# Attention's values, scores and transposes in one place of the first network's even steps

## What was changed

In the even steps 4 to 14 and 20 to 30 (`JOINT`, 12 steps), the scores of j + 1 and the transposes of j move from ahead of the first product to behind it, and the values of pair j - 1 (`JOINT_O`), which stood ahead of the odd first product of the step before, follow them. These values are written to bank 5, the bank of the odd first product, so they wait for `g_ready` of step n - 1, and the odd first product n + 1 waits for their `x_lo_done`. ScalarE takes their x_hi behind g_hi of n - 1 and copies the transposed probabilities behind it; VectorE takes x_lo inside the even argument and the masks behind it. The other steps stay as they were.

```diff
+    JOINT = [n for n in range(4, MIX, 2) if n not in (C, C + LAG1)]
+    JOINT_O = [FIRST + n // 2 - 1 for n in JOINT]
@@ def o_bank(j):
+            if j in JOINT_O:
+                return ps[:, 5, 0:NB * QB].rearrange("r (u c) -> r u c", u=2)
@@ def scores(j):
-                    pe.wait_ge(x_lo_done, j - 1)
+                    pe.wait_ge(x_lo_done, j - 2 if j - 2 in JOINT_O else j - 1)
@@ def transpose_probs(j):
-                if j == PAIRS - 1:
-                    pe.wait_ge(x_lo_done, j)
@@ def weigh_values(j):
-                if j > FIRST:
+                if j in JOINT_O:
+                    pe.wait_ge(g_ready, 2 * (j + 1 - FIRST))
+                elif j > FIRST:
                     pe.wait_ge(masked, NB * min(j + 2, PAIRS))
@@ def first_product(n):
+                if n - 1 in JOINT:
+                    pe.wait_ge(x_lo_done, FIRST + n // 2)
+            def scores_and_transposes(j):
+                if j + 1 < PAIRS:
+                    scores(j + 1)
+                transpose_probs(j)
+
             def ahead_of_first(n):
                 j = FIRST + n // 2
-                if 0 < n < MIX and n % 2 == 0:
-                    if j + 1 < PAIRS:
-                        scores(j + 1)
-                    transpose_probs(j)
-                if 1 < n < MIX and n % 2 == 1:
+                if 0 < n < MIX and n % 2 == 0 and n not in JOINT:
+                    scores_and_transposes(j)
+                if 1 < n < MIX and n % 2 == 1 and j not in JOINT_O:
                     weigh_values(j)
+
+            def behind_first(n):
+                if n in JOINT:
+                    scores_and_transposes(FIRST + n // 2)
+                    weigh_values(FIRST + n // 2 - 1)
 
                 if n >= 2 and not opens_tile(behind - 1):
                     first_product(n)
+                behind_first(n)
@@ ScalarE:
-                if FIRST < j < PAIRS - 1:
+                if FIRST < j < PAIRS - 1 and 2 * (j - FIRST) not in JOINT:
                     act.wait_ge(masked, NB * (j + 2))
                 if 1 < n < MIX and n % 2 == 1:
-                    x_hi_part(j)
+                    if j not in JOINT_O:
+                        x_hi_part(j)
-                if 0 < n < MIX and n % 2 == 0:
+                if 0 < n < MIX and n % 2 == 0 and n not in JOINT:
                     copy_probs_t(j)
                 if n >= 1:
                     g_hi_part(n - 1)
+                if n in JOINT:
+                    x_hi_part(j - 1)
+                    copy_probs_t(j)
@@ VectorE, mask_scores(j):
+                if 2 * (j - 1 - FIRST) in JOINT:
+                    dve.wait_ge(pt_sb, j)
@@ VectorE, reduce_argument(n), ahead of the clamp:
+                if n in JOINT:
+                    x_lo_part(FIRST + n // 2 - 1)
@@ VectorE, step n:
-                if 0 < n < MIX and n % 2 == 0 and j + 1 < PAIRS:
+                if 0 < n < MIX and n % 2 == 0 and j + 1 < PAIRS and n not in JOINT:
                     mask_scores(j + 1)
                 if n >= 1 and not tile_ends(n - 1, LAG1):
                     g_cos(n - 1)
-                if 1 < n < MIX and n % 2 == 1:
+                if 1 < n < MIX and n % 2 == 1 and j not in JOINT_O:
                     x_lo_part(j)
                 reduce_argument(n)
+                if n in JOINT and j + 1 < PAIRS:
+                    mask_scores(j + 1)
```

## What the kernel has to compute

```python
k_sum = k.reshape(B, H, nb, block, D).max(axis=3)      # block 32
v_sum = v.reshape(B, H, nb, block, D).mean(axis=3)
scores_all = concat(masked scale * q @ k.T, scale * q @ k_sum.T + log(block))
a = softmax(scores_all)
x = a @ concat(v, v_sum)                # B, H, S, D = 2, 8, 768, 64
h = x @ w_in;   x = (h * cos(h)) @ w_out          # first network
h = x @ w_in2;  out = (h * tanh(softplus(h))) @ w_out2   # second network
```

## Baseline

| what | value |
|---|---|
| time, median of 3 | 602.07 us |
| profiled execution: its time, its span | 600.83 us, 598.8 us |
| granted TensorE clock, mean | 0.999 |
| TensorE busy | 589.1 us (98%), 3312 matmuls |
| VectorE busy | 474.7 us (79%) |
| ScalarE busy | 318.5 us (53%) |
| GpSimd busy | 259.3 us (43%) |
| chain that ended last | PE 88%, DVE 6% |
| 12 large matmuls of a second product in the chain, from 205.91 us | 2.77 us |
| L1038 clamp, L927 Sin, L1022 times h, at 209.36, 209.82 and 210.79 us | 0.43, 0.72 and 0.69 us |
| L848 x_hi and L1011 x_lo of a pair, at 216.02 and 216.62 us | 0.38 and 0.42 us |

### One profiled run, no edit

How to read it: one execution, slowest core, us unless ns; L and a number is a source line. 1 busy time by engine, 2 the same in 40 slices (tenths; PEclk the granted TensorE clock), 3 DMA queues, 4 the chain that set the end, 5 groups by cost and what they waited for, 6 DMA issues and landing times.

```text
span 598.8 us, 9017 instructions
## 1 busy us (share of the span) xinstructions
PE 589.1 (98%) x3312; PEld 471.8 (79%) x3312; DVE 474.7 (79%) x844; ACT 318.5 (53%) x628; POOL 259.3 (43%) x236
## 2 busy tenths in 40 slices
PE   7899999999999999999999999999999999999997
PEld 6677777777777778888887878888888888888885
DVE  6988888888866766778888799999976677767675
ACT  5955666556666562434333755545644444644452
POOL 5778877762322212367676335443222212212210
PEclk9999999999999999999999999999999999999999
DMA  8999413111121000223222100000100000100001
GB/s 272 315 332 315 122 47 102 52 50 39 39 55 40 18 1 18 54 88 107 75 101 88 36 0 1 1 1 1 71 0 1 0 2 1 70 1 1 1 1 70
DMA packets 29179, 38.72 MB, mean 65 GB/s; under 512 B 10832, under 2 KB 15696, under 8 KB 29136
## 3 DMA queue, kind: packets, MB, share of 16 engines
q1 hardware_dynamic: 29136, 38.15, 21.0%
HBM read 34.21 MB, written 3.15 MB: 62 GB/s over the span
## 4 chain that ended last, share of the span: by engine, by line
PE 88%; DVE 6%; DMA 1%; ACT 1%; issue 1%; SPq 1%; POOL 1%; DVEq 0%
PE ps L722 41%; PE ps L682 14%; PE ps L684 14%; PE ps L683 14%; PE ps L659 2%; PE ps L641 2%; DVE probs L1006 2%; DMA v_rows<-v_dram 1%; PE ps L621 1%; DVE arg L1030 1%; DVE turns L1027 1%; DVE arg L1036 1%; DVE probs L995 1%; DVE arg L1038 1%; SPq L316 0%
## 5 line engine op out<-in xcount | busy, mean ns | idle before, releaser
L682 PE MATMUL ps<-x_hi,win_hi 128*128 128x512 f32 x384 | 153.4, 399 | 0.0
L684 PE MATMUL ps<-x_hi,win_lo 128*128 128x512 f32 x384 | 150.4, 392 | 0.0
L683 PE MATMUL ps<-x_lo,win_hi 128*128 128x512 f32 x384 | 150.1, 391 | 0.0
L509 POOL TENSOR_TENSOR g_lo<-g_raw,g_hi 128x512 fp32r<-128x512 f32 x45 | 64.4, 1430 | 171.9 <-ACT g_hi L868 168.6
L505 POOL TENSOR_TENSOR g_lo<-arg,g_hi 128x512 fp32r<-128x512 f32 x48 | 69.6, 1450 | 93.5 <-ACT g_hi L865 93.5
L927 ACT ACTIVATE arg<-arg,bias_halfpi 128x512 f32<-128x512 f32 x48 | 34.8, 725 | 124.7 <-DVE arg L1038 124.7
L684 PEld LDWEIGHTS ps<-x_hi,win_lo 128*128 128x128 f32 x384 | 72.1, 188 | 16.2
L682 PEld LDWEIGHTS ps<-x_hi,win_hi 128*128 128x128 f32 x384 | 72.1, 188 | 16.0 <-issue 0.2
L683 PEld LDWEIGHTS ps<-x_lo,win_hi 128*128 128x128 f32 x384 | 72.2, 188 | 15.0
L722 PE MATMUL ps<-g_hi,wout_hi 128*128 128x512 f32 x192 | 75.7, 394 | 0.0
L722 PE MATMUL ps<-g_hi,wout_lo 128*128 128x512 f32 x192 | 75.4, 393 | 0.0
(11 more groups left out here) (98 smaller groups left out, 981.6 us busy)
## 6 DMA issues: line engine op xcount, KB each, us to landing
win_raw<-w_in_dram SPq DMA_DIRECT2D x32, 256.0 KB, 2.8
wout_raw<-w_out_dram SPq DMA_DIRECT2D x32, 256.0 KB, 3.5
v_rows<-v_dram SPq DMA_DIRECT2D x4, 768.0 KB, 8.6
keys_ring<-kw_dram SPq DMA_DIRECT2D x16, 192.0 KB, 3.2
v_ring<-vw_dram SPq DMA_DIRECT2D x16, 192.0 KB
out_dram<-result SPq DMA_DIRECT2D x12, 256.0 KB, 2.2
k_t<-k_dram SPq DMA_DIRECT2D x7, 400.0 KB, 9.4
q_ring<-q_dram SPq DMA_DIRECT2D x16, 128.0 KB, 3.5
```

What stands on the lines that cost most here:

```text
L509: nc.gpsimd.tensor_tensor(g2_lo[n % 3][:], g_raw[n % 2][:], g2_hi[n % 3][:].bitcast(F32), ALU.subtract).then_inc(g_lo_done, 1)
L682: nc.tensor.matmul(dst, win_hi[c][:, k, :], x_hi[t][k][:], start=(k == 0), stop=False)
L683: nc.tensor.matmul(dst, win_hi[c][:, k, :], x_lo[t][k][:], start=False, stop=False)
L684: last = nc.tensor.matmul(dst, win_lo[c][:, k, :], x_hi[t][k][:], start=False, stop=(k == KD - 1))
```

## Timing with the edit

New time over old: 1.0034, so close to no change.

The changed kernel took 603.86 us (median of 13 runs, 602.25 to 605.88), the kernel before 601.88 us beside it (13 runs, 599.58 to 603.46): ratio 1.0034, interval 1.0022 to 1.0046, so 2.0 us slower. The forecast was 598.2 us, with 595.5 to 601.5 as its range.

The account below looks back on a forecast made before the run. The prediction took TensorE, busy 98% of the span, as the bound. Savings of 2.4 us in returns and 1.6 us in waits, 4.0 us together with no lasting new wait, gave 598.2 us, range 595.5 to 601.5 us.

Parts of the forecast that it names:

- 2.4 us of switching: TensorE, joined scores, transposes and values: one return of 0.20 us from a small burst saved in each of 12 pairs.
- 1.6 us of waits: TensorE, transposes moved 2.7 us later: their 1.9 us of waits for normalised probabilities should mostly go, about 1.6 us.
- new waits at nothing: Values and later scores in the new order: no lasting new wait expected.
- the shadow of the second product: x_hi and x_lo of the values, 0.38 and 0.42 us, hidden under a second product of 2.77 us.
- the room that the later scores took from them: Scores come 2.7 us later, but exponentials started 6 us behind their masks before, so no lasting wait.
- the slack of 1.3 us: Values' bank, odd step: free after about 5.4 us, TensorE busy 6.7 us meanwhile, about 1.3 us spare.
- The 6.7 us: TensorE's work before the values: second product 2.77, first product 2.74, scores with transposes 1.15 us.
- The 5.4 us: Odd argument's start to cosine times h: 3.38 us, then clamp 0.43, Sin 0.72, multiply 0.69 and hand-overs.
- The strongest counter-case that the prediction named: VectorE stalls for x_lo in the even argument, bank free 1 us late per pair: about 610 us; slower-outcome chance 0.12.

## Looking back

### Why the prediction was wrong

A joint step is one of the 12 even steps (4 to 14 and 20 to 30) in which scores, transposes and values now stand together behind the first product. The prediction added up two gains, 2.4 us of switching and 1.6 us of waits, and put new waits at nothing; the kernel became 2.0 us slower.

**What held.** TensorE is the limit, and the matmuls cost what they had cost: two steps without a new wait took 13.01 us before and after. The first and second parts of the values' result (x_hi and x_lo) were taken in the shadow of the second product, and the exponentials had the room that the later scores took from them, but for the first odd step.

**The term that was not there: 12 returns of 0.20 us, 2.4 us.** I had read that the first large product behind the values holds the chain for 0.43 us and not 0.23, and took it for the price of every return from a burst of small work, so that joining two bursts would save one return per pair. In the kernel before, the product behind the transposes, at 209.83 us, has 0.23 us, and that row of the chain was there to be read. With the values joined behind the transposes the 0.20 us still come once per pair (12 products take 2.96 us behind them, 2.76 otherwise). Two kernels that differ only in whether transposes and values stand together or six large products apart differ by 0.02 us per pair in their traces (52.14 and 52.21 us for four pairs); their medians, 603.69 and 604.59 us, have intervals that overlap.

**The term that was too large: 1.6 us of waits of the transposes for the normalised probabilities.** I took the whole span's 1.9 us. Four of the seven waits, 1.1 us, stand ahead of 42 us, before any joint step. Of the 0.9 us behind it all went, but even these are not a steady cost: with only the steps 20 to 30 joint, the steps up to 18 are those of before, and that trace has 0.2 us of them.

**The main cause: 2.6 us of new waits of the values, where I forecast none.** They stand at the first and last steps of the two runs of joint steps: 1.19 us in step 4, 0.42 in step 14, 0.52 in step 15 and 0.46 in step 20. In step 15 the values wait for the masks of the next pair, in the other three for cosine times h of the odd step, which frees their bank. Against the 0.9 us that went they make 1.7 us of the 1.85 us by which the trace got longer behind step 2, and of the 2.0 us measured. With only the joint steps 4 to 14, TensorE lost 1.35 us up to step 16 and nothing behind it; with only the steps 20 to 30 it lost 0.29 us in their stretch; the whole change lost 1.36 and 0.52 us there. The joint steps in between are neutral: from step 5 to step 13 four of them lost 0.02 us together. And over eight changed kernels the trace grew with the waits: 3.5 us of waits of TensorE from 42 to 262 us went with 2.49 us more behind step 2, and 0.6 us with 0.42 us less, where the kernel before has 0.9 us. All this is read from one trace of each kernel. The times agree in part only: the first half of the joint steps took 602.84 us and the second 601.74, against 602.19, which add up to 0.2 us and not to 2.0.

The step of the prediction that failed here is the slack of 1.3 us: TensorE reaches the values 6.7 us behind the start of the odd argument, and their bank should be free after 5.4 us. The 6.7 us were right (6.57 us in step 3, 6.65 in step 13). The 5.4 us were worked out from one odd step at 219 us. In step 3 it took 7.62 us and in step 13 6.93 us. The trace before could have told: in its odd steps 3 to 13 cosine times h is done only 6.69 to 7.11 us behind the start of the argument, so that no slack was there to begin with. In the joint steps between the edges it held all the same, since their odd argument starts up to 7.4 us behind the even one and not 6.3 us, and the exponentials are in time (6.16 us in step 5, 5.68 in step 11).

Two things differ between the stretches. Up to step 15 GpSimd splits the weights (it is busy 10.03 of 13.00 us from 68.81 us in the kernel before, and 2.60 of 13.01 us from 205.94 us), and VectorE's operations beside it take longer: the clamp of step 13 took 1.40 us, that of step 27 0.43 us. The Trainium skill, "GPSIMD Engine Reference", section "Specifications", says that GpSimd's SBUF interfaces are shared with VectorE, with contention where an instruction of VectorE is in a 2-port perf mode or has two SBUF inputs. The clamp reads one tensor, the normalising two, and both got longer here (0.43 to 1.40 us and 0.66 to 1.15 us), so the trace agrees that they contend, though it doesn't show the mode. And the step at an edge is not like those in between. With the values put off and the scores not yet due, the argument of step 3 started 5.21 us behind that of step 2, while steady joint steps have 7.49 us, so the exponentials came 1.5 us late to the normalising inside it. At the end of the first run the values of pair 15, back in their old place, met masks whose scores had been put off by one product.

The four waits have thus not one reason. That of step 14 comes from VectorE's long operations in step 13, and no run shows that the order of the steps has a part in it. That of step 20 stands behind the border of two token tiles, where the argument of step 19 itself started late (at 158.32 us, with its first product over by 152.9 us), though its chain then took only 4.59 us.

Moving an edge did not remove its wait. With the joint steps 6 to 12 and 22 to 30 the beginning cost 0.8 us in step 6, and the end 0.3 us. With the burst 1.38 us later the waits for cosine times h went, and the wait for masks grew from 0.5 to 1.6 us. With the values of pair 15 put behind the first product of step 15 the next scores waited 1.5 us for x_lo. So no kernel shows the change without waits, and what it would then take is open.

The strongest counter-case that the prediction named, VectorE falling behind in each of the 12 pairs for 610 us, did not come about: in the steady steps VectorE had time to spare (it stood idle for 3.0 us before the argument at 208.53 us).

### What to carry to other kernels

When small work is moved to another place of a software pipeline, work out the first and the last turn of the new order by themselves, with durations from their own stretch: the steady turns may be neutral while each edge brings a wait. Read a slack in every stretch where it is needed: the 1.3 us read at 219 us were gone from 49 to 120 us, where the same chain took 6.7 to 7.1 us in the kernel before. A cost of switching that is seen behind one kind of work should be looked for behind every other kind of it before it is multiplied. And a wait of some tenths of a microsecond in one trace may be absent from the next trace of the same code.

### What the runs showed of the hardware

In the chain the first large product behind the values (16 matmuls of 120 rows by 64 columns) took 0.20 us longer, and the one behind the transposes (4 of 128 by 128) didn't; with both apart, six products took 1.59 and 1.39 us. By the starts of the matmuls the transposes gave way to a large product after 0.41 us and to the values after 0.58 us, so that joining the two saved only 0.02 us per pair. Which of the two kinds pays was not tried. VectorE's operations on 128x512 lengthened by up to 1.1 us beside GpSimd's splits: the third operation of the argument (arg from turns and arg), with both inputs in SBUF, from 0.69 to 1.78 us; the first (`turns`), which reads the bank of h, kept its 0.69 us beside such a split (208.53 us). And the start of the kernel, up to step 2, which is the same in all eight changed kernels, ended between 42.36 and 45.69 us in their traces, a spread larger than the effect under study.
